# Bonus term of a recurrent attention kernel computed per token on GpSimd, VectorE and ScalarE instead of TensorE

## The diff under test

The bonus number is now formed with tokens on partitions: GpSimd multiplies r by k and by u (`bonus_products`), VectorE sums over each head's 48 features (`bonus_sum`), and ScalarE multiplies the values by it, one instruction for each of 8 heads (`values_by_bonus`). The bonus matmuls go. r is loaded once more, by token; u is broadcast to all partitions. The decay table of r lies in PSUM instead of SBUF. From the third pair on the feature loads leave out the 16 padding rows of each half.

```diff
-        rk = [sb(f"rk{q}", [P, NP, CH], scope=att) for q in range(2)]
+        rN = sb("rN", [P, 2, 2, D], scope=att)
-        tab_r = sb("tab_r", [P, NP, CH], scope=att)
-        u_bd = sb("u_bd", [P, NP, 2], scope=att)
+        u_bc = sb("u_bc", [P, H, DH], scope=att)
+        tab_r = bank[7][:, :].rearrange("p (m t) -> p m t", m=NP)
...
                 if p >= 2:
                     sp.wait_ge(s_dec, 2 * p - 2)
-                    sp.wait_ge(s_rk, 2 * p - 2)
                 for dst, src in ((rT, r_feat), (kT, k_feat)):
-                    sp.dma_start(dst[:, slot], src[p]).then_inc(s_slot_f[slot], 16)
+                    for rows in (slice(0, P),) if p < 2 else PAIR:
+                        sp.dma_start(dst[rows, slot], src[p][rows]).then_inc(s_slot_f[slot], 16)
...
                 if p >= 2:
                     sp.wait_ge(s_kn, moves(2 * p - 3))
-                sp.dma_start(kN[:, slot], k_tok[p]).then_inc(s_slot_k[slot], 16)
+                    sp.wait_ge(s_bonus, 2 * p - 2)
+                for dst, src in ((rN, r_tok), (kN, k_tok)):
+                    sp.dma_start(dst[:, slot], src[p]).then_inc(s_slot_k[slot], 16)
...
+            def bonus_products(n):                       # GpSimd
+                p, q = divmod(n, 2)
+                r = rN[:, p % 2, q, :].rearrange("p (h e) -> p h e", h=H)
...
+                nc.gpsimd.tensor_tensor(r, r, kN[:, p % 2, q, :].rearrange("p (h e) -> p h e", h=H)[:, :, 0:DH],
+                                        ALU.mult).then_inc(s_rk, 1)
+                pool.wait_ge(s_rk, n + 1)
+                nc.gpsimd.tensor_tensor(r, r, u_bc[:, :, :], ALU.mult).then_inc(s_ruk, 1)
...
-            key_products(0)
+            pool.wait_ge(s_tab, 1)
+            bonus_products(0)
             pool.wait_ge(s_tabN, 1)
             keys_of(0)
-            key_products(1)
+            bonus_products(1)
             for n in range(NC):
                 p, q = divmod(n, 2)
                 if n + 1 < NC and (n + 2) % NCB:
                     keys_of(n + 1)
                 if n + 2 < NC:
-                    key_products(n + 2)
-                if q == 0:
-                    pool.wait_ge(s_slot_v[p % 2], 16 * (p // 2 + 1))
-                pool.wait_ge(s_bonus, n + 1)
-                nc.gpsimd.tensor_tensor(X[:, n, :] ..., vN ..., bonus ..., ALU.mult).then_inc(s_vc, 1)
+                    bonus_products(n + 2)
...
+            def bonus_sum(n):                            # VectorE
+                q = n % 2
+                dve.wait_ge(s_ruk, n + 1)
+                if n >= 2:
+                    dve.wait_ge(s_vc, n - 1)
+                nc.vector.tensor_reduce(bonus[:, q * H:(q + 1) * H],
+                                        rN[:, n // 2 % 2, q, :].rearrange("p (h e) -> p h e", h=H), AX.X, ALU.add)\
+                    .then_inc(s_bonus, 1)
             decay(0)
             decay(1)
+            bonus_sum(0)
             for n in range(NC):
                 if n:
                     rows_of(n - 1)
                 mask(n)
                 if (n + 1) % NCB:
                     hand_on(n)
-                bonus_of(n)
+                if n + 1 < NC:
+                    bonus_sum(n + 1)
                 if n + 2 < NC:
                     decay(n + 2)
...
+            def values_by_bonus(n):                      # ScalarE
+                p, q = divmod(n, 2)
+                if q == 0:
+                    act.wait_ge(s_slot_v[p % 2], 16 * (p // 2 + 1))
+                act.wait_ge(s_bonus, n + 1)
+                for h in range(H):
+                    done = nc.scalar.activation(X[:, n, h * DH:(h + 1) * DH], head_values(n, h), ACT.Copy,
+                                                scale=bonus[:, q * H + h:q * H + h + 1])
+                done.then_inc(s_vc, 1)
             for n in range(NC):
                 if n:
                     rowsT_of(n - 1)
                 if (n + 1) % NCB:
                     state_of(n)
+                values_by_bonus(n)
                 if n:
                     logit_of(n - 1)
...
             table_transposed()
             scores_of(0)
-            bonus_matmuls(0)
             update(0)
             for n in range(NC):
...
                 attend(n)
                 if n + 1 < NC:
-                    bonus_matmuls(n + 1)
                     if (n + 2) % NCB:
                         update(n + 1)
```

More of the change, by code:

```diff
@@ L39 @@
 HALVES = (slice(0, DP), slice(DP, P))
+PAIR = (slice(0, DH), slice(DP, DP + DH))
 GATE_EDGE = -1.5 * 2.0 ** -23
@@ L58, in build @@
     y_dram = nc.dram_tensor("y_dram", ((E + NOV) * BLK, D), F32).ap()
-    u_heads = u_tok.rearrange("a (m g e) -> g e m a", m=NP, g=2)
     w1_v = w1.rearrange("e (k p) f -> e p k f", p=P)
@@ L262, in build @@
         s_const = sem("s_const")
-        s_zero = sem("s_zero")
         s_zrow = sem("s_zrow")
@@ L277, in build @@
         s_rk = sem("s_rk")
-        s_bon = sem("s_bon")
+        s_ruk = sem("s_ruk")
         s_bonus = sem("s_bonus")
@@ L460, in load_pair @@
                     sp.wait_ge(s_dec, 2 * p - 2)
-                    sp.wait_ge(s_rk, 2 * p - 2)
                 for dst, src in ((rT, r_feat), (kT, k_feat)):
-                    sp.dma_start(dst[:, slot], src[p]).then_inc(s_slot_f[slot], 16)
+                    for rows in (slice(0, P),) if p < 2 else PAIR:
+                        sp.dma_start(dst[rows, slot], src[p][rows]).then_inc(s_slot_f[slot], 16)
                 if p == 0:
-                    sp.wait_ge(s_zero, 1)
-                    for g in range(2):
-                        sp.dma_start(u_bd[g * DP:g * DP + DH, :, g:g + 1], u_heads[g], allow_slow_non_contiguous=True).then_inc(s_small, 16)
+                    sp.dma_start(u_bc[:, :, :].rearrange("p h e -> p (h e)"), u_tok.to_broadcast([P, D]))\
+                        .then_inc(s_small, 16)
                 if p >= 2:
                     sp.wait_ge(s_kn, moves(2 * p - 3))
-                sp.dma_start(kN[:, slot], k_tok[p]).then_inc(s_slot_k[slot], 16)
+                    sp.wait_ge(s_bonus, 2 * p - 2)
+                for dst, src in ((rN, r_tok), (kN, k_tok)):
+                    sp.dma_start(dst[:, slot], src[p]).then_inc(s_slot_k[slot], 16)
                 if p >= 2:
@@ L546, in _ @@
             nc.gpsimd.memset(ones_b[:, :], 1.0).then_inc(s_const, 1)
-            def key_products(n):
+            def bonus_products(n):
                 p, q = divmod(n, 2)
+                r = rN[:, p % 2, q, :].rearrange("p (h e) -> p h e", h=H)
                 if q == 0:
[L552 to L555, removed]
+                    pool.wait_ge(s_slot_k[p % 2], 32 * (p // 2 + 1))
+                if n == 0:
+                    pool.wait_ge(s_small, 16)
+                nc.gpsimd.tensor_tensor(r, r, kN[:, p % 2, q, :].rearrange("p (h e) -> p h e", h=H)[:, :, 0:DH],
+                                        ALU.mult).then_inc(s_rk, 1)
+                pool.wait_ge(s_rk, n + 1)
+                nc.gpsimd.tensor_tensor(r, r, u_bc[:, :, :], ALU.mult).then_inc(s_ruk, 1)
             def keys_of(n):
                 p, q = divmod(n, 2)
-                if q == 0 or n == NCB + 1:
-                    pool.wait_ge(s_slot_k[p % 2], 16 * (p // 2 + 1))
                 if moves(n) >= 3:
@@ L672, in _ @@
             chain = Chain(dve, s_dve)
-            nc.vector.memset(u_bd[:, :, :], 0.0).then_inc(s_zero, 1)
+            nc.vector.memset(bank[6][:, 0:D], 0.0)
             dve.wait_ge(s_w, 16)
@@ L695, in decay @@
                 if q == 0:
-                    dve.wait_ge(s_slot_f[p % 2], 32 * (p // 2 + 1))
+                    dve.wait_ge(s_slot_f[p % 2], 32 + 64 * (p // 2))
                 if n >= 3:
@@ L727, in rows_of @@
                 nc.vector.tensor_tensor(X[:, n, :], bank[4 + n % 2][:, 0:D], X[:, n, :], ALU.add).then_inc(s_X, 1)
-            def bonus_of(n):
+            def bonus_sum(n):
                 q = n % 2
-                dve.wait_ge(s_bon, n + 1)
+                dve.wait_ge(s_ruk, n + 1)
                 if n >= 2:
                     dve.wait_ge(s_vc, n - 1)
-                nc.vector.tensor_copy(bonus[:, q * H:(q + 1) * H], bank[6][:, D:D + H]).then_inc(s_bonus, 1)
-            nc.vector.memset(bank[6][:, 0:D], 0.0)
+                nc.vector.tensor_reduce(bonus[:, q * H:(q + 1) * H],
+                                        rN[:, n // 2 % 2, q, :].rearrange("p (h e) -> p h e", h=H), AX.X, ALU.add)\
+                    .then_inc(s_bonus, 1)
             decay(0)
             decay(1)
+            bonus_sum(0)
             dve.wait_ge(s_const, 2)
@@ L1047, in _ @@
             act.wait_ge(s_tabT, 1)
-            nc.scalar.activation(tab_kN[:, :, :].rearrange("p h e -> p (h e)"), bank[7][:, :], ACT.Copy).then_inc(s_tabN, 1)
+            nc.scalar.activation(tab_kN[:, :, :].rearrange("p h e -> p (h e)"), bank[5][:, :], ACT.Copy).then_inc(s_tabN, 1)
             for n in range(NC):
@@ L1177, in _, with stay_warm @@
             mm = nc.tensor.matmul
-            def stay_warm(count, rhs):
```

(9 more changed lines are left out.)

## The program it belongs to

```python
for t in range(S):
    kt, vt, rt = (k[:, :, t], v[:, :, t], r[:, :, t])
    cur = np.einsum('bhd,bhe->bhde', u[None] * kt, vt)      # the bonus
    y[:, :, t] = np.einsum('bhd,bhde->bhe', rt, state + cur)
    state = w[None, :, :, None] * state + np.einsum('bhd,bhe->bhde', kt, vt)
```

## Baseline

| what | value |
|---|---|
| median of 3 runs | 368.19 us (366.28 to 369.27) |
| the profiled execution, its own time | 367.17 us |
| span of its profile | 365.4 us |
| busy, share of the span | PE 95%, DVE 59%, ACT 40%, POOL 29% |
| chain that ended last | PE 85%, DVE 6%, issue 3%, DMA 2% |
| in the stretch 30 to 70 us, by tens: PE busy | 8.27, 9.96, 8.70, 8.96 us |
| the same, DVE | 9.20, 6.41, 7.39, 6.95 us |
| the same, ACT | 4.34, 3.77, 4.65, 4.88 us |
| the same, POOL | 7.55, 9.48, 9.84, 7.64 us |

### Its profile

The page is one execution under the profiler, slowest core; times in us unless marked ns, Lnnn a source line. Parts: engine busy times, 40 slices in busy tenths (PEclk is TensorE's granted clock), DMA queues, the critical chain, the costliest instruction groups (busy, mean ns, idle before and its releaser), DMA issues.

```text
span 365.4 us, 7357 instructions
## 1 busy us (share of the span) xinstructions
PE 346.1 (95%) x3091; PEld 329.9 (90%) x3091; DVE 216.0 (59%) x376; ACT 147.2 (40%) x251; POOL 107.5 (29%) x110
## 2 busy tenths in 40 slices
PE   5898889888999999999999999999999999999996
PEld 5687779774999999999999999879999997999996
DVE  6978589455886868677575881683155308405530
ACT  1133255413456464737272553275211337521122
POOL 4897999512120203011010000746300004400000
PEclk9999899998999999999999999999999999999999
DMA  7969979931787595959594600500300120000012
GB/s 243 379 219 366 358 278 354 360 92 43 222 298 252 180 324 200 342 202 349 184 284 160 246 23 23 153 23 22 109 0 3 43 86 2 0 2 0 0 45 87
DMA packets 30533, 59.90 MB, mean 164 GB/s; under 512 B 2737, under 2 KB 18226, under 8 KB 30498
## 3 DMA queue, kind: packets, MB, share of 16 engines
q1 hardware_dynamic: 23426, 45.83, 36.0%
q10 hardware_dynamic: 5216, 7.87, 6.1%
q0 software_dynamic: 1856, 5.70, 5.3%
HBM read 48.97 MB, written 10.42 MB: 163 GB/s over the span
## 4 chain that ended last, share of the span: by engine, by line
PE 85%; DVE 6%; issue 3%; POOL 2%; DMA 2%; ACT 1%; POOLq 0%; DVEq 0%
PE bank L1308 23%; PE bank L1310 23%; PE bank L1309 23%; PE bank L1193 3%; PE bank L1243 2%; PE bank L1239 2%; PE bank L1182 2%; PE bank L1316 1%; PE bank L1251 1%; DMA XG<-y_dram,y_pos 1%; DVE scores L707 1%; PE bank L1453 1%; PE bank L1222 1%; PE bank L1211 1%; DVE r_dec L700 1%
## 5 line engine op out<-in xcount | busy, mean ns | idle before, releaser
L418 DVE TENSOR_TENSOR w_l<-raw,w_h 128x1536 fp32r<-128x1536 f32 x29 | 50.4, 1758 | 9.7 <-ACT w_h L413 9.7
L1310 PE MATMUL bank<-xT_h,w_l 128*128 128x256 f32 x186 | 52.6, 283 | 0.0
L413 ACT ACTIVATE w_h<-raw 128x1536 fp32r<-128x1536 f32 x32 | 47.1, 1485 | 13.7 <-DVE inv L808 7.8
L1309 PE MATMUL bank<-xT_l,w_h 128*128 128x256 f32 x186 | 52.6, 283 | 0.0
L1308 PE MATMUL bank<-xT_h,w_h 128*128 128x256 f32 x186 | 52.6, 283 | 0.0
L623 POOL DMA_INDIRECT x_in<-x_dram,inv x16 | 18.8, 1172 | 94.9 <-PE bank L1316 85.3
L1308 PE MATMUL bank<-w_h,hT_h 128*128 128x384 f32 x128 | 43.4, 339 | 0.0
L1310 PE MATMUL bank<-w_h,hT_l 128*128 128x384 f32 x128 | 42.9, 335 | 0.0
L1309 PE MATMUL bank<-w_l,hT_h 128*128 128x384 f32 x128 | 42.8, 334 | 0.0
L1092 ACT ACTIVATE hT_h<-bank 128x512 fp32r<-128x512 f32 x28 | 16.5, 594 | 48.4 <-PE bank L1310 48.4
L1310 PEld LDWEIGHTS bank<-xT_h,w_l 128*128 128x128 f32 x186 | 35.7, 192 | 0.0
(11 more groups left out here) (213 smaller groups left out, 810.9 us busy)
## 6 DMA issues: line engine op xcount, KB each, us to landing
raw<-w SPq DMA_DIRECT2D x28, 768.0 KB, 6.3
vN<-v_tok SPq DMA_DIRECT2D x6, 576.0 KB, 5.3
rT<-r_feat SPq DMA_DIRECT2D x6, 512.0 KB, 5.2
kT<-k_feat SPq DMA_DIRECT2D x6, 512.0 KB, 7.5
kN<-k_tok SPq DMA_DIRECT2D x6, 512.0 KB, 7.9
raw<-w ACTq DMA_DIRECT2D x4, 768.0 KB, 10.5
y_dram<-y_out SPq DMA_DIRECT2D x16, 192.0 KB, 1.9
y_dram<-zero SPq DMA_DIRECT2D x1, 2496.0 KB
```

The lines of the kernel that those rows point to most:

```text
L413: nc.scalar.activation(parts[n][3], raw_of(n), ACT.Copy).then_inc(s_high, 1)
L418: eng.tensor_tensor(low, raw_of(n), high.bitcast(F32), ALU.subtract).then_inc(s_low[kind], 1)
L1309: mm(dst, left_h, right_l, start=False, stop=False)
L1310: return mm(dst, left_l, right_h, start=False, stop=(k == last_k))
```

## On the chip

Slower: a run takes 2.2% more time than it did.

The changed kernel took 376.33 us (median of 4 runs, 374.78 to 377.43) where the kernel before took 367.69 in the same session: a ratio of 1.0223, 95% interval 1.0179 to 1.0268. The forecast was 369.5 us with a range that ended at 375. The profiled execution took 375.44 us, its span is 373.7. Some executions of one and the same kernel run several us longer at a lower granted TensorE clock; the ratios leave these out, the medians do not.

What follows compares the result with a forecast made beforehand. The prediction took the VectorE-ScalarE loop as the limit: nine loops 48.2 us plus 8 for two stateless chunks, rows from 17.6 to 73.8 us instead of 73.07; with 0.9 for loads and splits, +1.6: 369.5 us, range 364 to 375.

Steps and rivals of the forecast that it cites:

- its loop: Per chunk: rows, mask, state sum 2.22 us; four state instructions 1.20; eight ScalarE instructions 1.9; about 5.35 us.
- TensorE's saved 0.43 us per chunk: Bonus matmuls on TensorE: removing them from 12 chunks saves about 5.2 us if TensorE stays the limit; most was expected lost.
- Eight value instructions: ScalarE, 48 columns each: put at 0.24 us apiece, 1.9 us with the wait, inside each chunk's loop.
- The two chunks without a state: Chunks that skip the state instructions: estimated at 4.0 us each, 8 us together.
- the first addition of rows: VectorE's rows of chunk 0: expected to start at 17.6 us instead of 17.32.
- The 0.9 us set aside for loads and weight splits on ScalarE: Loads issued and first weight split on ScalarE after chunk 3: lie in the loop, may add 0.9 us.
- the sum: Loop stage to chunk 11's rows plus ScalarE's loads and weight split: +1.6 us over the kernel before.
- the last rows: VectorE's rows of chunk 11: expected to start at 73.8 us instead of 73.07.
- Half of the r decay: r decay on VectorE, 1308 ns on average: may come down to about half with its table read from PSUM.

Runs made afterwards that it cites:

- the compact layout: Changed kernel with k and v by token laid out without unused padding columns, 1.9 MB less to load: 376.42 us, ratio 1.0237.
- the state first: Changed kernel with ScalarE taking the state of chunk n ahead of the transposed rows of chunk n-1: 376.42 us, ratio 1.0203.

## Looking back

### Why the prediction was wrong, though its loop was right

The change made the kernel slower by 2.2% (376.33 us, ratio 1.0223). Two parts of it carry this. The larger is the loop that the eight ScalarE instructions per chunk closed: VectorE adds a chunk's rows, masks the next scores and adds up the state, ScalarE scales the state and multiplies the values by the bonus, and only then can VectorE add the next rows, every 5.33 us. With the values moved one chunk ahead in ScalarE's order, and nothing else, the ratio fell from 1.0223 to 1.0078, 5.3 us. The smaller is that leaving out the padding rows split each feature load into transfers that reach one half of the partitions: while they were in the queues the DMA engines moved about 230 GB/s where they moved near 400 with whole loads. With whole loads put back alone the ratio fell from 1.0223 to 1.0142, 3.0 us by the ratios (371.28 us, 5.1 by the medians), and the kernel before with only this part of the change took 371.31 us, ratio 1.012. With both taken back, and the bonus still on GpSimd, VectorE and ScalarE, the kernel took 366.64 us, ratio 0.9983 (0.9951 to 1.0015).

Point by point:

- The forecast held that TensorE's saved 0.43 us per chunk would not reach the end, as the loop takes over. Right. It put the loop at 5.35 us; the trace has 5.33. Eight value instructions took 1.90 us, as forecast. With four more of them per chunk the step was 6.07 us and the total 381.81 us.
- An instruction of 48 columns took 320 ns on average and each further one followed after 0.23 us ((1.90 - 0.32) / 7). The Trainium skill, page "ScalarE: Activation LUTs", section "What ACT_TABLE_LOAD costs", gives 280 ns and 0.833 ns per column for an instruction with one pointer operand and an overlap of about 93 ns between two: an estimate of 320 and 227 ns by that page. The trace agrees.
- The two chunks without a state were put at 4.0 us and took 3.69; the first addition of rows was put at 17.6 us and came at 18.39. These two terms nearly cancel (0.79 against 0.62), which is luck. Why the first rows come late is open: loading and decaying the keys first did not bring them forward. The 0.9 us set aside for loads and weight splits on ScalarE did not show as such: outside the two long steps the loop ran at 5.32 to 5.39 us.
- The step that failed: the feature loads had no term in the sum. The forecast looked for loads only where ScalarE issues them, and gave nothing for the transfers that the change splits. In the trace the sixth and seventh steps took 10.07 and 6.78 us, 6.2 us over two loops; with whole loads they took 5.80 and 5.46. The sum had the last rows at 73.8 us; they came at 79.98, and with whole loads at 75.18.
- That is not the whole miss. With whole loads the kernel was still 1.4% slower than the one before, 5.2 us where the sum had 1.6. Of this, 1.35 us is the first rows, which came at 18.95 us there; the rest is not broken down. It grows with a lower clock: of the four runs the profiled one, 369.59 us at a mean granted clock of 0.995, was the fastest, and the one at 0.982 took 373.02.
- What slows the loads is the half. The kernel before with the same bytes in two transfers of 64 partitions took 373.43 us, ratio 1.0146, and moved 223 GB/s at full DMA share in a stretch where it moved 382 with whole ones. The Trainium skill says why, on page "SBUF — State Buffer", section "Door 1: The DMA port swizzle (why `[64,N]` ≈ `[32,N]`)": partitions 0 to 63 lie behind 8 of the 16 ports for DMA, 64 to 127 behind the other 8, with about 218 GB/s for 8 ports and 436 for 16. The traces agree in the main: 223 to 260 against about 400, a ratio of 0.58 in the matched stretch where the page has 0.50; other loads share the queues there.
- How the slow loads become time: not, or not mainly, through data that lands late. In the changed kernel the chain of waits goes through a pause of TensorE of 3.80 us in the sixth step and through a key decay of 3.42 us on VectorE in the seventh; the wait for the late k, 0.62 us, is not on it. In the kernel before with halves the chain lies on TensorE: two pauses of 2.16 us where the kernel before had 0.51 and 1.25 at the same instructions, and behind the second the granted clock stood at 0.50 (1.2 GHz) for some 17 us instead of 3.4, with sixteen matmuls of the scores at 2.01 us instead of 1.09. The clock of the changed kernel was 0.50 from about 48 to 58 us too, but its chain ran over ScalarE and VectorE there for the most part.
- Less volume was no cure: 1.9 MB less of k and v left the changed kernel at 376.42 us. More volume was no harm: 1 MB more in whole transfers made it faster.
- Half of the r decay was forecast to go, and it did (1308 to 676 ns), but in the changed kernel the key decay beside it rose from 722 to 1508 ns, once 3.67 us beside a GpSimd instruction of 3.46. With that GpSimd work cut in pieces the decay took 1.36 us, and the total stayed at 376.0 us, so the long decay did not set the total. Nor does moving the table to PSUM explain most of the rise: with this alone in the kernel before the key decay rose only to 860 ns, and the ratio was 0.9952 (0.9916 to 0.9988). The page "SBUF — State Buffer" of the Trainium skill, section "SBUF: two separate sides", calls the port pair that GpSimd shares with a VectorE instruction of two SBUF inputs an exclusive lock for a whole instruction; these durations agree.
- Open: why TensorE pauses. It was 3.5 us with the compact layout and with the GpSimd work in pieces, and at most 1.8 us with whole loads alone; but with twelve value instructions or the state first the longest was 0.7 and 1.0 us beside the same slow loads, and with whole loads and the values ahead it was 3.3. So slow loads alone neither bring the pause nor are needed for it, though the two pauses of the kernel before grew with them. A hint that no run tested: the trace has a DMA queue called "instruction" that carries packets of about 16 KB, 26 in the kernel before and 24 in the changed one, and one of them stands inside the 3.80 us, at 46.8 us. Open too is the 1.4 us that the profiled run lost behind the stage; the variants lost between 0.0 and 1.8 us there.

### What to carry to other kernels

Before moving work to an idle engine, write down the loop that it joins: which instructions stand in program order between this chunk's result and the next one's, and add their durations. If the moved work needs nothing from the loop, as the values here, place it one step ahead; that made 5.3 to 5.9 us of difference for the same instructions. And cutting a load to fewer partitions can cost more than the bytes it saves: keep transfers across both halves, and read GB/s beside the DMA share, because a share of 1.0 at 230 GB/s is not a full load. When a step is longer than the sum of its instructions, look at TensorE's pauses and at the granted clock behind them before blaming the load that lands late.

### What the runs showed of the hardware that was not expected

- Transfers to one half of the partitions held the DMA engines at a share of 1.0 and lowered the rate of all loads together: 223 GB/s where 382 were moved in an otherwise equal stretch.
- VectorE's product of two SBUF operands took up to 3.67 us beside a GpSimd instruction of 3.46 us, and 0.68 us at its shortest. A product with one operand in PSUM took 676 ns on average in the same stage.
- TensorE can pause for 3.8 us in straight-line code with no wait that the profile shows, and what stands behind it in another engine's order pays for it.
- The granted clock fell to 0.50 after such pauses, and how long it stayed there differed: 3.4 us in the kernel before, behind a pause of 1.25 us, and some 17 us in the same kernel with halved loads, behind one of 2.16 us, though TensorE was busy all through that stretch (16.00 of 16 us from 44 to 60).
